# Attention front of a three-stage transformer block on one core: first pair's inputs in pieces, zero matmuls at the launch, last output tile in two column halves

## The chip, the cores and the metric

One core of one Trainium2 chip runs the whole program. The metric is the device time of one launch in microseconds (us). The kernel before has a median of 515.27 us over 3 runs (513.85 to 515.84). A difference of less than 0.5% (2.6 us) can't be told from no change by a measurement of this kernel.

## The reference

Three stages, in float32, with batch 2, 8 heads, 768 tokens and head size 64 (512 channels):

```python
# 1: attention. Local band of +-15 tokens, and 24 block summaries (32 tokens each)
k_sum = k.reshape(B, H, nb, block, D).max(axis=3)
v_sum = v.reshape(B, H, nb, block, D).mean(axis=3)
scores_l = scale * q @ k.T                     # kept only where |i - j| < 16
scores_s = scale * q @ k_sum.T + log(block)
a = softmax([masked scores_l, scores_s]);  x = a @ [v, v_sum]
# 2: token mixing of low rank, then a dense layer pair
u = x + (x.T @ U @ V).T;  y = u + relu(u @ w_ch1) @ w_ch2
# 3: mixed with the token before, then gated
xk = mu_k * y + (1 - mu_k) * y_prev;  xr = mu_r * y + (1 - mu_r) * y_prev
out = sigmoid(xr @ w_r) * (relu(xk @ w_k) ** 2 @ w_v)
```

## The kernel before, in words

**Engines.** TensorE (PE) multiplies, ScalarE (ACT) and VectorE (DVE) move and transform, GpSimd (POOL) builds tables and windows, SyncE (SP) issues nearly all loads and stores. Each engine has one program in a written order, and waits on semaphores. Nothing reorders it but the waits.

**Attention.** A pair is two heads of one batch (8 pairs; 4 of the first batch). Its inputs are the transposed queries `qt` (384 KB), transposed padded keys `kT` (400 KB), transposed values `vT` (384 KB) and value windows `vwin` (580 KB), in 3 buffers each (`vT`: 2). Its 768 tokens are cut into 12 windows of 64. A unit `v` is four of these windows (3 units a pair, 12 for the first batch, `NU`). For each unit: `scores(v)` (L755, 16 matmuls of 64x64 weights and 120 columns: 96 band columns and 24 summaries), `masked_max(v)` on DVE (L555), `exps(v)` on ACT (L409), `transpose_p(v)` on PE (L790), `copy_PT(v)` on ACT (L415), `times_v(v)` on PE (L797) and `normalise(v)` on DVE (L588).

**What each pair needs beside that.** `kwin` holds each window's 96 key columns and 24 block maxima. For pair 0 ACT copies it: all 12 windows in one instruction (L431) as soon as `kT` has landed, then the block maxima into all 12 (L434), which DVE computes in `block_max(0)` (L541). For later pairs POOL does both (`windows`, L325; `summaries`, L330). The block means of the values: DVE sums `vT` in `block_sum(p)` (L549), PE turns the sums (`block_sums`, L786), DVE writes the means (`means`, L570), and POOL spreads them into all 12 windows of `vwin` (`spread`, L353), after which `times_v` of that pair may start. PE's `block_sums(0)` goes into a column range of the score bank of unit 1, so it stands at the head of `scores(1)` (table `MEANS_AT`, L34).

**Order on DVE** (L606 on): block_max(0), block_sum(0), masked_max(0), masked_max(1), means(0), block_max(1), masked_max(2), block_sum(1), normalise(0), means(1), masked_max(3), normalise(1), masked_max(4), normalise(2), block_max(2), masked_max(5), normalise(3), block_sum(2), masked_max(6), split_mix(0), normalise(4), means(2), masked_max(7) and so on. **Order on PE** (L855 on): waits for the identity, scores(0), scores(1), transpose_p(0), scores(2), transpose_p(1), scores(3), times_v(0), transpose_p(2), block_sums(1), times_v(1), scores(4) and so on; in the round v=4 u_times_x(0) is added, and in the round v=5 times_v(4), a wait for split_mix(0) and block_sums(2) stand ahead of transpose_p(5), three `turn_x` and scores(7).

**Order of the loads.** SP's queue (L224 on): kT0, vT0, kT1, vwin0, vT1, vwin1, kT2, qt2, U, V, mu, vT2, vwin2, kT3 and so on. ACT's queue, beside it: the first 256 columns of qt0 (L405), its other 512 (L406), and all of qt1 (L407). The load of vT2 waits for `block_sum(0)`.

**After attention of the first batch**, the dense stages run on PE without a gap: attention of the second batch is woven between the first stage's matmuls. Products are made from high and low halves: `split3` (L747) issues three matmuls for each 128 rows of the sum.

**Last stage** (L969 on): four chunks k of 384 tokens, each in three token tiles t of 128. For each tile, `split3` over 8 row blocks, 24 matmuls of 128x128 weights and 512 columns, into a PSUM bank (7, 4, 5), then one DVE multiplication with the gate (L737), then one store of 256 KB from SP (L285); SP waits for all stores at the end (L287).

Of the kernel before, what the change touches and what calls it, by code (L numbers as in the profile page):

```python
# [8 lines left out]
C = H * D  # L9
# [14 lines left out]
VC = 2 * D + 1  # L24
NBUF = 3
UNITS = 3
NU = UNITS * PAIRS
# [5 lines left out]
PB, VB = 5, 6  # L33
MEANS_AT = {1: 0, 12: 4, 13: 5, 16: 6, 19: 7}  # L34
MEANS_STEP = {2: 1, 5: 2, 8: 3}
# [44 lines left out]
def build(nc, qT, kT_in, vT_in, vw_in, Um, V4_in, mu_in, wp, out):  # L80
# [3 lines left out]
    with ExitStack() as ctx:  # L84
# [53 lines left out]
        spread_done = sem("spread_done")  # L138
        q0_in, small_in, mu_ok = sem("q0_in"), sem("small_in"), sem("mu_ok")
        kmax_done, ksum0_done, ksum_done, vm_done = sem("kmax_done"), sem("ksum0_done"), sem("ksum_done"), sem("vm_done")  # L140
# [13 lines left out]
        gate_done, res_done = sem("gate_done"), sem("res_done")  # L154
        out_done = [sem(f"out_done{j}") for j in range(3)]

        def need(eng, s, n):
# [33 lines left out]
        def _(sp):  # L191
            def load_k(p):
                need(sp, kmax_done, p - NBUF + 1)
                need(sp, kw_done, p - NBUF)
                if p == NBUF:
                    sp.wait_ge(kw0_done, 1)
                sp.dma_start(kT[p % NBUF][:, :], kT_in[p]).then_inc(k_in[p % NBUF], 16)
# [28 lines left out]
            load_k(1)  # L226
            load_v(0)
            load_vT(1)
            load_v(1)
# [50 lines left out]
            for b in range(B):  # L280
                for c in range(2):
                    for t in range(3):
                        sp.wait_ge(res_done, 6 * b + 3 * c + t + 1)
                        r0 = S * b + CH * c + 128 * t
                        sp.dma_start(out_rows[r0:r0 + 128, :], res[:, t, :]).then_inc(out_done[t], 16)  # L285
            for t in range(3):
                sp.wait_ge(out_done[t], 64)  # L287

        @block.gpsimd
        def _(pool):  # L290
            nc.gpsimd.memset(wide[:, :], 0.0).then_inc(pool_step, 1)
            nc.gpsimd.memset(ident[:, :], 0.0).then_inc(pool_step, 1)
# [59 lines left out]

            def spread(p, before, count):  # L353
# [4 lines left out]
                src = bass.AP(a.tensor, a.offset, [list(a.ap[0]), [0, NW], list(a.ap[1])])  # L358
                nc.gpsimd.tensor_copy(vwin[p % NBUF][BAND:EPS_ROWS, :, :], src).then_inc(spread_done, 1)
                pool.wait_ge(spread_done, p + 1)  # L360

# [42 lines left out]
        def _(act):  # L404
            act.dma_start(qt[0][:, 0:4 * HALF], qT[0, :, 0:4 * HALF]).then_inc(q0_in, 16)  # L405
            act.dma_start(qt[0][:, 4 * HALF:S], qT[0, :, 4 * HALF:S]).then_inc(q_in[0], 16)  # L406
            act.dma_start(qt[1][:, :], qT[1]).then_inc(q_in[1], 16)  # L407

# [17 lines left out]
            def u_keep(b, d, c, src, n):  # L426
                act.wait_ge(xv_done, n)
                nc.scalar.activation(x_out(b, d, c), src, ACT.Copy).then_inc(yt_done, 1)

            act.wait_ge(k_in[0], 16)  # L430
            nc.scalar.activation(kwin[0][:, :, 0:BAND], windows_of(0), ACT.Copy).then_inc(kw0_done, 1)  # L431
            act.wait_ge(kmax_done, 1)
            a = kmax[0][:, :]
            nc.scalar.activation(kwin[0][:, :, BAND:COLS], bass.AP(a.tensor, a.offset, [list(a.ap[0]), [0, NW], list(a.ap[1])]),  # L434
                                 ACT.Copy).then_inc(ksum0_done, 1)
            exps(0)
# [103 lines left out]
        def _(dve):  # L540
            def block_max(p):  # L541
                dve.wait_ge(k_in[p % NBUF], 16 * (p // NBUF + 1))
                need(dve, ksum_done, p - 2)
                if p == 2:
                    dve.wait_ge(ksum0_done, 1)
                x = kT[p % NBUF][:, WINDOW:WINDOW + S].rearrange("c (n r) -> c n r", r=BLOCK)
                nc.vector.tensor_reduce(kmax[p % 2][:, :], x, AX.X, ALU.max).then_inc(kmax_done, 1)
# [22 lines left out]
            def means(p):  # L570
                dve.wait_ge(means_done, p + 1)
                dve.wait_ge(zero_ok, 1)
                need(dve, spread_done, p - NBUF + 1)
# [147 lines left out]
            for k in range(4):  # L721
# [11 lines left out]
                for t in range(3):  # L733
                    dve.wait_ge(g_done, 14 * k + 11 + t + 1)
                    dve.wait_ge(gate_done, 3 * k + t + 1)
                    need(dve, out_done[t], 16 * k)
                    nc.vector.tensor_tensor(res[:, t, :], bank(V_BANK[t]), gate[:, t, :], ALU.mult).then_inc(res_done, 1)  # L737

        @block.tensor
        def _(pe):  # L740
# [14 lines left out]
            def scores(v):  # L755
# [6 lines left out]
                if v == 1:  # L762
                    pe.wait_ge(q_in[0], 16)
                if u == 0 and p > 0:
                    pe.wait_ge(q_in[p % NBUF], 16 * (p // NBUF + 1))
                    pe.wait_ge(kw_done, p)
                    pe.wait_ge(ksum_done, p)
# [29 lines left out]
            def times_v(v):  # L797
                p, u = divmod(v, UNITS)
                pe.wait_ge(pt_done, v + 1)
                if u == 0:  # L800
                    pe.wait_ge(ones_ok, p + 1)
                    pe.wait_ge(spread_done, p + 1)
                need(pe, xn_done, v)
# [165 lines left out]
            for k in range(4):  # L969
# [18 lines left out]
                for t in range(3):  # L988
                    if t > 0:
                        pe.wait_ge(gate_done, 3 * k + t)  # L990
                    a = slice(128 * t, 128 * t + 128)
                    rows = []
                    for f in range(8):
                        w = slice(512 * (f % 2), 512 * (f % 2) + 512)
                        rows.append((h_hi[:, f, a], h_lo[:, f, a], m2_hi[:, 6 + f // 2, w], m2_lo[:, 6 + f // 2, w]))
                    split3(bank(V_BANK[t]), rows).then_inc(g_done, 1)

# [45 lines left out]
```

## Time and profile before

| | us |
|---|---|
| median of 3 runs (lowest, highest) | 515.27 (513.85, 515.84) |
| profiled execution, its own time | 512.3 |
| its span, first to last instruction | 510.5 |
| outside the span | 1.8 |
| PE busy | 497.6 (97%) |
| DVE, ACT, POOL busy | 255.0, 202.0, 44.3 |

How to read it: the span is the time from the first to the last instruction, the rest lies around it. All durations below come from this one execution, which is 3.0 us faster than the median of the timed runs. An instruction's duration contains its way through the pipeline, so the step from one matmul to the next is shorter than a matmul's duration.

### The profile page before, as it was taken

How to read it: one execution, taken by the hardware profiler on the slowest of the kernel's cores; microseconds unless marked ns; L12 is line 12 of the kernel's file. 1: busy time of each engine (PE TensorE's matmuls, PEld its weight loads, DVE VectorE, ACT ScalarE, POOL GpSimd, SP SyncE). 2: the span in 40 equal slices, each digit the busy share in tenths (PEclk: the TensorE clock that was granted, in tenths of full speed). 3: DMA queues.
4: the chain of work that ended last, by engine and by line, in shares of the span. 5: the costliest groups of instructions: out<-in, count | busy, mean ns of one | idle time of the engine just before them, and what ended most of it. 6: DMA issues, size and time to landing. Idle time of an engine off the chain costs nothing.

```text
span 510.5 us, 8498 instructions
## 1 busy us (share of the span) xinstructions
PE 497.6 (97%) x3400; PEld 462.8 (91%) x3400; DVE 255.0 (50%) x593; ACT 202.0 (40%) x401; POOL 44.3 (9%) x61
## 2 busy tenths in 40 slices
PE   4899999999999999999999999999999999999997
PEld 3679999999999999999999999999889889989985
DVE  5786654645445355354453544775534643552501
ACT  5585531532442244240431413554723632551410
POOL 5693310301000000000000000000000000000000
PEclk9999999999999999999999999999999999999999
DMA  8998432111112022132231331300010010001001
GB/s 281 351 290 255 151 107 89 44 51 73 43 41 83 1 84 79 42 126 84 83 123 42 126 123 43 123 1 0 1 42 22 1 38 25 1 21 42 0 1 62
DMA packets 12871, 40.83 MB, mean 80 GB/s; under 512 B 1696, under 2 KB 1824, under 8 KB 12832
## 3 DMA queue, kind: packets, MB, share of 16 engines
q1 hardware_dynamic: 12400, 39.50, 23.8%
q10 hardware_dynamic: 432, 0.79, 0.4%
q8 instruction: 27, 0.44, 0.4%
q14 instruction: 12, 0.10, 0.1%
HBM read 37.13 MB, written 3.15 MB: 79 GB/s over the span
## 4 chain that ended last, share of the span: by engine, by line
PE 91%; DMA 4%; DVE 2%; ACT 1%; issue 1%; SPq 0%; ACTq 0%; DVEq 0%
PE ps L742 88%; DMA vT<-in_vT 4%; PE ps L794 2%; PE ps L745 1%; DVE u_lo L706 1%; ACT xa L504 1%; DVE xa L700 1%; ACT P L413 0%; DVE P L563 0%; ACT m_hi L484 0%; DVE vsum L553 0%; ACT PT L420 0%; DVE scratch L737 0%; DVE mixr L585 0%; DVE yT L668 0%
## 5 line engine op out<-in xcount | busy, mean ns | idle before, releaser
L742 PE MATMUL ps<-u_hi,w_hi 128*128 128x384 f32 x256 | 87.4, 341 | 0.0
L742 PE MATMUL ps<-h_hi,w_hi 128*128 128x384 f32 x256 | 87.1, 340 | 0.0
L742 PE MATMUL ps<-h_hi,w_lo 128*128 128x384 f32 x256 | 85.9, 335 | 0.0
L742 PE MATMUL ps<-h_lo,w_hi 128*128 128x384 f32 x256 | 85.9, 335 | 0.0
L742 PE MATMUL ps<-u_hi,w_lo 128*128 128x384 f32 x256 | 85.9, 335 | 0.0
L742 PE MATMUL ps<-u_lo,w_hi 128*128 128x384 f32 x256 | 85.9, 335 | 0.0
L467 ACT ACTIVATE h_hi<-ps 128x384 fp32r<-128x384 f32 x64 | 31.4, 491 | 117.3 <-PE ps L742 117.1
L663 DVE SCALAR_TENSOR_TENSOR h_lo<-ps,h_hi 128x384 fp32r<-128x384 f32 x64 | 35.7, 557 | 67.5 <-ACT h_hi L467 67.4
L668 DVE TENSOR_TENSOR yT<-ps,yT 128x384 f32<-128x384 f32 x64 | 35.5, 555 | 53.9 <-PE ps L742 53.9
L742 PEld LDWEIGHTS ps<-u_hi,w_hi 128*128 128x128 f32 x256 | 48.1, 188 | 1.8 <-issue 1.5
L742 PEld LDWEIGHTS ps<-h_hi,w_hi 128*128 128x128 f32 x256 | 48.0, 188 | 1.5 <-issue 1.5
L742 PEld LDWEIGHTS ps<-u_lo,w_hi 128*128 128x128 f32 x256 | 48.1, 188 | 0.0
L742 PEld LDWEIGHTS ps<-h_lo,w_hi 128*128 128x128 f32 x256 | 48.1, 188 | 0.0
L742 PEld LDWEIGHTS ps<-h_hi,w_lo 128*128 128x128 f32 x256 | 48.0, 188 | 0.0
L742 PEld LDWEIGHTS ps<-u_hi,w_lo 128*128 128x128 f32 x256 | 48.0, 188 | 0.0
L742 PE MATMUL ps<-u_hi,m_hi 128*128 128x384 f32 x128 | 43.1, 336 | 0.7 <-DVE yT L668 0.7
L484 ACT ACTIVATE w_hi<-wraw 128x1024 fp32r<-128x1024 f32 x30 | 31.7, 1056 | 29.8 <-PE ps L742 29.8
L682 DVE TENSOR_TENSOR w_lo<-wraw,w_hi 128x1024 fp32r<-128x1024 f32 x30 | 36.8, 1225 | 13.3 <-ACT w_hi L484 13.1
L742 PE MATMUL ps<-u_hi,m_lo 128*128 128x384 f32 x128 | 43.0, 336 | 0.0
L742 PE MATMUL ps<-u_lo,m_hi 128*128 128x384 f32 x128 | 43.0, 336 | 0.0
L413 ACT ACTIVATE P<-P,nmax 128x120 f32<-128x120 f32 x96 | 30.0, 386 | 26.2 <-DVE nmax L563 26.2
L742 PE MATMUL ps<-m_hi,h_lo 128*128 128x512 f32 x96 | 37.8, 394 | 0.0
(88 smaller groups left out, 733.8 us busy)
## 6 DMA issues: line engine op xcount, KB each, us to landing
wraw<-in_w SPq DMA_DIRECT2D x42, 512.0 KB, 3.5
vwin<-in_vw SPq DMA_DIRECT2D x8, 580.5 KB, 11.0
kT<-in_kT SPq DMA_DIRECT2D x8, 400.0 KB, 8.2
vT<-in_vT SPq DMA_DIRECT2D x8, 384.0 KB, 10.9
out<-scratch SPq DMA_DIRECT2D x12, 256.0 KB, 2.0
qt<-in_qT SPq DMA_DIRECT2D x6, 384.0 KB, 11.2
qt<-in_qT ACTq DMA_DIRECT2D x1, 384.0 KB, 8.9
U<-in_U SPq DMA_DIRECT2D x1, 384.0 KB, 12.0
```

The costliest lines, as they stand in the source:

```text
L413: nc.scalar.activation(p, p, ACT.Exp, bias=nmax[v % 3][:, k:k + 1], scale=-1.0).then_inc(e_done, 1)
L467: nc.scalar.activation(h_hi[:, g, :], bank(BANK[g], CH), ACT.Relu).then_inc(hhi_done, 1)
L484: nc.scalar.activation(part_dst(kind, j, b, Q, True), wraw[:, (n - 1) % 2, :], ACT.Copy)\
L504: nc.scalar.activation(xa[:, p % 2, 0, :], mixed_in(b, c, p)[0], ACT.Copy, scale=mu[:, p // DC, 0, p % DC:p % DC + 1])\
L663: nc.vector.scalar_tensor_tensor(out=h_lo[:, g, :], in0=acc, scalar=0.0, in1=h_hi[:, g, :].bitcast(f32), op0=ALU.max, op1=ALU.subtract).th ...
L668: nc.vector.tensor_tensor(x_out(b, d, c), acc, x_out(b, d, c), ALU.add).then_inc(drained, 1)
L682: nc.vector.tensor_tensor(part_dst(kind, j, b, Q, False), wraw[:, (n - 1) % 2, :], part_dst(kind, j, b, Q, True).bitcast(f32), ALU.subtrac ...
L700: nc.vector.scalar_tensor_tensor(out=xa[:, p % 2, 1, :], in0=mixed_in(b, c, p)[1], scalar=mu[:, p // DC, 1, p % DC:p % DC + 1], in1=xa[:, ...
L706: nc.vector.tensor_tensor(mixed_out(u_lo, p), xa[:, p % 2, 1, :], mixed_out(u_hi, p).bitcast(f32), ALU.subtract)\
L742: return nc.tensor.matmul(o, lhsT, rhs, start=start, stop=stop)
L745: return nc.tensor.matmul(o, x, ident[:, :], start=start, stop=False, is_transpose=True)
L794: last = nc.tensor.transpose(ps[0:COLS, 512 * PB + 128 * k:512 * PB + 128 * k + 128], P[v % 3][:, k, :], ident[:, :])
```

## The change

1. At the launch POOL first writes zeros to a 128x128 part of `xnat`; PE then multiplies these by themselves 10 times into the bank of the later block means, and no longer waits for the identity before scores(0).
2. ACT builds pair 0's `kwin` in four instructions: windows 0 to 7, their summaries, windows 8 to 11, their summaries. scores(0) and scores(1) wait for the first two only, scores(2) for all.
3. `block_sums(0)` moves from the head of scores(1) to behind it, into another bank (`means_bank(0)` is bank 7).
4. The spread of pair 0's means is cut in two POOL copies: windows 0 to 3, and, behind `summaries(1)` and `ones(0)`, windows 4 to 11. times_v(0) waits for the first, times_v(1) for both.
5. On DVE masked_max(3) goes ahead of normalise(0) and means(1).
6. qt1 comes in two pieces: columns 0 to 255 from ACT's queue, 256 to 767 from SP's, between vwin0 and vT1. scores(3) waits for the first, scores(4) for the second.
7. The last tile (k=3, t=2) is computed as columns 0 to 255 into bank 5 and then 256 to 511 into bank 6 (24 matmuls each), with two DVE multiplications and two stores.

The diff, cut to its core (left out: the new semaphores, the count of the spread's steps, and the renumbered waits on `kw0_done`, `ksum0_done` and `spread_done`):

```diff
+WARM = 10
-MEANS_AT = {1: 0, 12: 4, 13: 5, 16: 6, 19: 7}
+MEANS_AT = {12: 4, 13: 5, 16: 6, 19: 7}
 def means_bank(p):
+    if p == 0:
+        return x_bank(0, 0)
 def means_before(v):
     steps = sum(1 for at in MEANS_STEP if at + 2 <= v)
-    return steps + sum(1 for at in MEANS_AT if at < (v - 1 if v < NU + 1 else v))
+    return (steps + 1 if steps else 0) + sum(1 for at in MEANS_AT if at < (v - 1 if v < NU + 1 else v))
@@ SP
             load_k(1)
             load_v(0)
+            sp.dma_start(qt[1][:, 4 * HALF:S], qT[1, :, 4 * HALF:S]).then_inc(q_in[1], 16)
             load_vT(1)
...
-                        sp.dma_start(out_rows[r0:r0 + 128, :], res[:, t, :]).then_inc(out_done[t], 16)
+                        if (b, c, t) == (B - 1, 1, 2):
+                            sp.dma_start(out_rows[r0:r0 + 128, 0:256], res[:, t, 0:256]).then_inc(out_done[t], 16)
+                            sp.wait_ge(res_done, 13)
+                            sp.dma_start(out_rows[r0:r0 + 128, 256:C], res[:, t, 256:C]).then_inc(out_done[t], 16)
@@ POOL
+            nc.gpsimd.memset(xnat[:, 0, 0:128], 0.0).then_inc(warm_ok, 1)
             nc.gpsimd.memset(wide[:, :], 0.0).then_inc(pool_step, 1)
...
             windows(1)
-            spread(0, kw_done, 1)
+            spread(0, kw_done, 1, 0, 4)
             summaries(1)
             ones(0)
+            spread(0, ones_ok, 1, 4, NW)
             ones(1)
@@ ACT
-            act.dma_start(qt[1][:, :], qT[1]).then_inc(q_in[1], 16)
+            act.dma_start(qt[1][:, 0:4 * HALF], qT[1, :, 0:4 * HALF]).then_inc(q1_in, 16)
...
             act.wait_ge(k_in[0], 16)
-            nc.scalar.activation(kwin[0][:, :, 0:BAND], windows_of(0), ACT.Copy).then_inc(kw0_done, 1)
+            first_windows(0, 8)
             act.wait_ge(kmax_done, 1)
-            nc.scalar.activation(kwin[0][:, :, BAND:COLS], ...).then_inc(ksum0_done, 1)
+            first_summaries(0, 8)
+            first_windows(8, NW)
+            first_summaries(8, NW)
@@ DVE
             block_sum(1)
+            masked_max(3)
             normalise(0)
             means(1)
-            masked_max(3)
...
-                    nc.vector.tensor_tensor(res[:, t, :], bank(V_BANK[t]), gate[:, t, :], ALU.mult).then_inc(res_done, 1)
+                    if (k, t) == (3, 2):
+                        nc.vector.tensor_tensor(res[:, t, 0:256], bank(V_BANK[t], 256), gate[:, t, 0:256], ALU.mult).then_inc(res_done, 1)
+                        dve.wait_ge(g_done, 14 * k + 11 + t + 2)
+                        nc.vector.tensor_tensor(res[:, t, 256:C], bank(6, 256), gate[:, t, 256:C], ALU.mult).then_inc(res_done, 1)
@@ PE
-            pe.wait_ge(ident_ok, 1)
+            pe.wait_ge(warm_ok, 1)
+            for _ in range(WARM):
+                mm(bank(x_bank(0, 0), 128), xnat[:, 0, 0:128], xnat[:, 0, 0:128], True, True)
             scores(0)
             scores(1)
+            pe.wait_ge(ident_ok, 1)
+            block_sums(0)
...
+                    halves = ((V_BANK[t], 0, 256), (6, 256, C)) if (k, t) == (3, 2) else ((V_BANK[t], 0, C),)
+                    for at, lo, hi in halves:
+                        if at == 6:
+                            pe.wait_ge(gate_done, 12)
+                        rows = []
+                        for f in range(8):
+                            w = slice(512 * (f % 2) + lo, 512 * (f % 2) + hi)
+                            rows.append((h_hi[:, f, a], h_lo[:, f, a], m2_hi[:, 6 + f // 2, w], m2_lo[:, 6 + f // 2, w]))
+                        split3(bank(at, hi - lo), rows).then_inc(g_done, 1)
```

## Rows read from the trace of the kernel before

**Rows 1.** The page: busy time by engine, and the DMA's tenths in 40 slices.
```profile
PE 497.6 (97%) x3400; PEld 462.8 (91%) x3400; DVE 255.0 (50%) x593; ACT 202.0 (40%) x401; POOL 44.3 (9%) x61
...
DMA  8998432111112022132231331300010010001001
```
**Rows 2.** The chain that ended last, in order of time: start, length, what.
```profile
6.69 13.91 DMA vT<-in_vT
...
341.27 166.01 PE ps L742 x816
```
**Rows 3.** Timeline, 20 to 45 us: start, length, engine, line, operation, [idle before, releaser].
```profile
20.62 0.95 DVE L553 TENSOR_REDUCE vsum<-vT 128x24 f32<-128x768 f32 x1 [0.20 <-DMA vT<-in_vT]
...
22.97 0.40 PE L742 MATMUL ps<-ident,vsum 128*24 128x128 f32 x2 [0.20 <-DVE mixr L585]
```
**Rows 4.** Stretches of time: busy PE, PEld, DVE, ACT, POOL, clock, DMA share, GB/s.
```profile
2.00:6.00 4.00, 0.17 (x4) 0.20 (x8) 1.24 (x2) 2.78 (x3) 3.03 (x12) 1.00 1.00 371
6.00:10.00 4.00, 4.00 (x50) 2.66 (x53) 2.85 (x19) 2.28 (x8) 1.14 (x1) 1.00 1.04 303
...
18.00:20.60 2.60, 2.48 (x54) 1.83 (x53) 2.38 (x12) 1.91 (x6) 1.39 (x3) 1.00 1.00 283
```
**Rows 5.** Timeline, 0 to 22 us, columns as in the third group.
```profile
0.91 0.20 POOL L292 MEMSET ident<- 128x128 f32 x1
...
4.19 1.16 ACT L431 ACTIVATE kwin<-kT 128x1152 f32<-128x1152 f32 x1 [0.76 <-DMA kT<-in_kT]
4.19 0.95 DVE L547 TENSOR_REDUCE kmax<-kT 128x24 f32<-128x768 f32 x1 [4.19 <-DMA kT<-in_kT]
...
5.26 0.43 ACT L434 ACTIVATE kwin<-kmax 128x288 f32<-128x288 f32 x1
...
5.83 1.08 PE L742 MATMUL ps<-kwin,qt 64*64 64x120 f32 x16 [5.83 <-ACT kwin L434]
...
7.39 1.08 PE L742 MATMUL ps<-kwin,qt 64*64 64x120 f32 x16
7.42 1.25 ACT L413 ACTIVATE P<-P,nmax 128x120 f32<-128x120 f32 x4 [1.73 <-DVE nmax L563]
...
8.40 1.11 PE L794 MATMUL ps<-ident,P 128*120 128x128 f32 x4
...
12.18 0.64 PE L742 MATMUL ps<-kwin,qt 64*64 64x120 f32 x16 [0.78 <-issue]
...
13.37 0.65 PE L794 MATMUL ps<-ident,P 128*120 128x128 f32 x4
...
13.92 0.12 POOL L323 MEMSET vwin<- 96x12 f32 x1 [1.89 <-DMA vwin<-in_vw]
...
14.71 0.28 DVE L563 CUSTOM_DVE_ANT_0 P<-ps,mask 128x120 f32<-128x120 f32 x1
```
**Rows 6.** A stretch of dense stages without a gap, columns as in the fourth group.
```profile
191.85:328.12 136.27, 136.27 (x791) 135.72 (x791) 66.81 (x94) 43.96 (x66) 0.00 (x0) 1.00 0.28 93
```
**Rows 7.** PE's timeline, 179 to 193 us.
```profile
179.69 1.47 PE L745 MATMUL ps<-ident,xnat 128*128 128x128 f32 x12
```
**Rows 8.** Timeline of the last tile, 485 us to the last instruction.
```profile
501.84 0.39 PE L742 MATMUL ps<-m_lo,h_hi 128*128 128x512 f32 x1
501.84 0.19 PEld L742 LDWEIGHTS ps<-m_hi,h_lo 128*128 128x128 f32 x1
...
506.88 0.40 PE L742 MATMUL ps<-m_hi,h_lo 128*128 128x512 f32 x1
507.31 0.69 DVE L737 TENSOR_TENSOR scratch<-ps,scratch 128x512 f32<-128x512 f32 x1 [4.80 <-PE ps L742]
```
**Rows 9.** DVE's forms over the run: busy, mean ns of one, idle before.
```profile
L668 DVE TENSOR_TENSOR yT<-ps,yT 128x384 f32<-128x384 f32 x64 | 35.5, 555 | 53.9 <-PE ps L742 53.9
```
**Rows 10.** DMA, 506 to 511 us in 40 slices, and the issue's us to landing.
```profile
GB/s 0 0 0 0 0 0 0 0 0 0 0 0 0 0 0 0 0 0 0 0 0 0 82 279 426 360 426 360 164 0 0 0 0 0 0 0 0 0 0 0
...
out<-scratch SPq DMA_DIRECT2D x1, 256.0 KB, 2.0
```

More of the change, by code:

```diff
@@ L155, in build, with spreads @@
         out_done = [sem(f"out_done{j}") for j in range(3)]
+        def spreads(p):
+            return p + 2
         def need(eng, s, n):
@@ L351, in split_part, with spread @@
                     .then_inc(wlo_done, 1)
-            def spread(p, before, count):
+            def spread(p, before, count, lo=0, hi=NW):
                 pool.wait_ge(before, count)
@@ L357, in spread @@
                 a = vm[BAND:EPS_ROWS, p % NBUF, :]
-                src = bass.AP(a.tensor, a.offset, [list(a.ap[0]), [0, NW], list(a.ap[1])])
-                nc.gpsimd.tensor_copy(vwin[p % NBUF][BAND:EPS_ROWS, :, :], src).then_inc(spread_done, 1)
-                pool.wait_ge(spread_done, p + 1)
+                src = bass.AP(a.tensor, a.offset, [list(a.ap[0]), [0, hi - lo], list(a.ap[1])])
+                nc.gpsimd.tensor_copy(vwin[p % NBUF][BAND:EPS_ROWS, lo:hi, :], src).then_inc(spread_done, 1)
+                pool.wait_ge(spread_done, spreads(p) if hi == NW else 1)
             def u_low_early(n):
@@ L428, in u_keep, with first_windows, first_summaries @@
                 nc.scalar.activation(x_out(b, d, c), src, ACT.Copy).then_inc(yt_done, 1)
+            def first_windows(lo, hi):
+                a = windows_of(0)
+                src = bass.AP(a.tensor, a.offset + HALF * lo, [list(a.ap[0]), [HALF, hi - lo], [1, BAND]])
+                nc.scalar.activation(kwin[0][:, lo:hi, 0:BAND], src, ACT.Copy).then_inc(kw0_done, 1)
+            def first_summaries(lo, hi):
+                a = kmax[0][:, :]
+                src = bass.AP(a.tensor, a.offset, [list(a.ap[0]), [0, hi - lo], list(a.ap[1])])
+                nc.scalar.activation(kwin[0][:, lo:hi, BAND:COLS], src, ACT.Copy).then_inc(ksum0_done, 1)
             act.wait_ge(k_in[0], 16)
-            nc.scalar.activation(kwin[0][:, :, 0:BAND], windows_of(0), ACT.Copy).then_inc(kw0_done, 1)
+            first_windows(0, 8)
             act.wait_ge(kmax_done, 1)
-            a = kmax[0][:, :]
-            nc.scalar.activation(kwin[0][:, :, BAND:COLS], bass.AP(a.tensor, a.offset, [list(a.ap[0]), [0, NW], list(a.ap[1])]),
-                                 ACT.Copy).then_inc(ksum0_done, 1)
+            first_summaries(0, 8)
+            first_windows(8, NW)
+            first_summaries(8, NW)
             exps(0)
@@ L572, in means @@
                 dve.wait_ge(zero_ok, 1)
-                need(dve, spread_done, p - NBUF + 1)
+                if p >= NBUF:
+                    dve.wait_ge(spread_done, spreads(p - NBUF))
                 a = vm[BAND:COLS, p % NBUF, :]
@@ L736, in _ @@
                     need(dve, out_done[t], 16 * k)
-                    nc.vector.tensor_tensor(res[:, t, :], bank(V_BANK[t]), gate[:, t, :], ALU.mult).then_inc(res_done, 1)
+                    if (k, t) == (3, 2):
+                        nc.vector.tensor_tensor(res[:, t, 0:256], bank(V_BANK[t], 256), gate[:, t, 0:256], ALU.mult).then_inc(res_done, 1)
+                        dve.wait_ge(g_done, 14 * k + 11 + t + 2)
+                        nc.vector.tensor_tensor(res[:, t, 256:C], bank(6, 256), gate[:, t, 256:C], ALU.mult).then_inc(res_done, 1)
+                    else:
+                        nc.vector.tensor_tensor(res[:, t, :], bank(V_BANK[t]), gate[:, t, :], ALU.mult).then_inc(res_done, 1)
         @block.tensor
@@ L763, in scores @@
                     pe.wait_ge(q_in[0], 16)
+                if v == 2:
+                    pe.wait_ge(kw0_done, 2)
+                    pe.wait_ge(ksum0_done, 2)
+                if v == 3:
+                    pe.wait_ge(q1_in, 16)
+                if v == 4:
+                    pe.wait_ge(q_in[1], 16)
                 if u == 0 and p > 0:
-                    pe.wait_ge(q_in[p % NBUF], 16 * (p // NBUF + 1))
+                    if p > 1:
+                        pe.wait_ge(q_in[p % NBUF], 16 * (p // NBUF + 1))
                     pe.wait_ge(kw_done, p)
@@ L801, in times_v @@
                     pe.wait_ge(ones_ok, p + 1)
-                    pe.wait_ge(spread_done, p + 1)
+                    pe.wait_ge(spread_done, spreads(p) if p > 0 else 1)
+                if v == 1:
+                    pe.wait_ge(spread_done, spreads(0))
                 need(pe, xn_done, v)
@@ L991, in _ @@
                     a = slice(128 * t, 128 * t + 128)
[L992 to L996, printed above, removed]
+                    halves = ((V_BANK[t], 0, 256), (6, 256, C)) if (k, t) == (3, 2) else ((V_BANK[t], 0, C),)
[7 more added lines that the diff above has]
+                        split3(bank(at, hi - lo), rows).then_inc(g_done, 1)
 def layouts(i):
```

10 lines of the change are left out of this document (6 added, 4 removed).

## The prediction

> **What bounds the kernel now.** I read the page first: PE is busy 97% of the span, and the DMA engines are full in the first three or four of 40 slices [rows 1]. Then the chain of waits in order of time. Most of it is PE itself, the last piece alone 166 us without a gap, but at the start stands one long piece that is no engine: the load of vT2, issued at 6.69 us and landed 13.91 us later, at 20.60 us [rows 2]. So there are three parts: a front of some 37 us in which units of attention pass from engine to engine, a body in which PE has no gap, and a tail behind PE's last matmul. The change touches the first and the third. A lead won in the front is worth something only if it still exists where PE's body begins.
>
> The timeline around 20.6 us decides that. DVE comes to block_sum(2) having waited just 0.20 us for vT2 to land. Its program order puts masked_max(6) and split_mix(0) behind it, and PE is released by split_mix(0) (mixr, L585) at 22.97 us for block_sums(2), with transpose_p(5), three turns and scores(7) queued behind that wait [rows 3]. Everything after 22.97 us thus hangs on the landing of vT2. Is this landing itself movable? The stretches say no: the 16 DMA engines are busy all the time from 2 us to 20.6 us, at 371, 303 and 283 GB/s in the ones shown [rows 4]. vT2 lands when what is queued ahead of it has landed, and the change takes no byte out of that queue.
>
> **The change part by part.** The sum is made against the profiled execution (512.3 us; 510.5 span and 1.8 around it).
>
> *Zeros and multiplications at the launch.* POOL's memset of 128x128 costs 0.20 us, as ident's does [rows 5], and shifts POOL's tables by that; the mask is first read by masked_max(0) some 7 us in, the identity now only by block_sums(0). PE starts at about 1.0 us. Four float32 transposes of 128 columns take 1.11 us early and 0.65 us later, the first 16 score matmuls 1.08 us against 0.64 us later [rows 5]; the profile gives the granted clock as 1.00, the upper of its two levels (2.4 GHz), in every stretch shown [rows 4], so the durations are what tells slow from fast. At the early pace (1.11 less one pipeline of some 0.44, by three: 0.22 us each) ten take 2.4 us, and end at 3.5 us, well ahead of scores(0) at 5.8 us: cost nothing, covered by the wait for kT0. If PE is fast when scores(0) starts, scores(0), scores(1) and the transposes of unit 0 save 0.44, 0.44 and 0.46 us. If the 2.3 us of idleness behind them undoes it, they save nothing.
>
> *kwin in pieces.* ACT's copies follow 1.16 us for 1152 columns and 0.43 us for 288 [rows 5], so 0.19 us fixed and 0.85 ns a column. Eight windows (768 columns) take 0.84 us and end at 5.03 us instead of 5.35. But the summaries need DVE's maxima, 4.19 + 0.95 = 5.14 us, and started at 5.26 us before; 192 columns take 0.35 instead of 0.43 us. scores(0) gains 0.08 us. The other two pieces (0.51 and 0.27 us) end at 6.4 us, in front of exps(0), before which ACT was idle for 1.73 us until 7.42 [rows 5]: nothing.
>
> *block_sums(0) behind scores(1).* The two matmuls with their wait for vsum lie between scores(0), which ends at 5.83 + 1.08 = 6.91 us, and scores(1), which starts at 7.39 us [rows 5]; scores(1) starts 0.5 us sooner.
>
> *Spread in two copies, masked_max(3) first.* One more fixed cost on POOL, about 0.2 us (taken from ACT's), hidden where POOL waits 1.89 us for vwin1 until 13.92 us. scores(3) ends at 12.18 + 0.64 = 12.82 us, but masked_max(3) started at 14.71 us, behind means(1) [rows 5]: up to 1.9 us sooner.
>
> *qt1 in two pieces.* ACT's queue holds 256 KB less, SP's 256 KB more ahead of vT2; one more issue on SP, as long as the others there (0.45 us), delays the issues behind it, vT2's own by up to 0.3 us, but that one spends 13.9 us in the queue [rows 2]. Since both queues are served by the same full engines, the bytes ahead of vT2 are the same: nothing. Bounds: 0 and 256 KB at 303 GB/s [rows 4], 0.87 us later; I take 0, since ACT's share, 0.79 MB before, has to be over by then either way. The Trainium skill (DMA: Bandwidth & Descriptors, on arbitration) has each DMA engine go round the queues it has work for; by that rule a lighter ACT queue gives SP's loads earlier turns but does not change when both are through, which makes the same sum.
>
> *The front's sum.* Without the gate the lead would be 0.08 + 0.44 + 0.46 + 1.9, about 2.8 us. With it, DVE waits at block_sum(2) for 3 us instead of 0.20, and what is left is 0.20 us [rows 3]. I take -0.2; ends: 0 and -2.8.
>
> *Last tile in halves.* The matmul step is 5.04 us over 22 steps between the two starts shown, 0.229 us at 512 columns [rows 8], and 136.27 / 791 = 0.172 us at 384 [rows 6]. That is 0.44 ns a column and about 4 ns fixed; at 256 columns 0.116 us. The new last start lies 47 x 0.116 behind the first, the old 23 x 0.229, and the last matmul is some 0.11 us shorter: 5.45 against 5.27, less 0.11, PE ends 0.08 us later. This needs a weight load every 0.116 us. Twelve turns, each with its own 128x128 weights, take 1.47 us, (1.47 - 0.27) / 11 = 0.109 us a step [rows 7]: it fits. The other bound is a load's whole duration of 0.19 us [rows 8]: 48 x 0.19 = 9.1 us instead of 5.5. I take +0.1, by the turns. The Trainium skill (TensorE: Matmul & The Clock Gate, back-to-back issue gap) speaks against halves: in streams of load and matmul pairs it has about 81 ns at 128 columns and 131 at 512. An estimate from that page is 64 ns fixed per matmul, so 24 more would cost 1.5 us and the tail would lose; the rows at 384 and 512 columns contradict it, with 4 ns.
>
> Behind PE: DVE's 0.69 us at 512 columns [rows 8] and 0.555 at 384 [rows 9] give 0.42 at 256, -0.27 us. The store's 256 KB move in seven slices of 0.125 us, about 0.7 us of its 2.0 to landing [rows 10]; half of that is saved, -0.35 us (ends 0 and -0.35). The first half's store is over 2.8 us before and hides. Bank 6 held gate sums that were read long before. Tail: +0.1 - 0.27 - 0.35 = -0.5.
>
> *Sum:* -0.2 - 0.5 = -0.7 us: 511.6 for the profiled execution. Against the median of the timed runs, 3.0 us above it, 515.27 - 0.7 = 514.6 us.
>
> **The rivals.**
>
> *A: the lead survives.* vT2 lands sooner than 20.6 us, or timed runs have their PE slow for longer than the profiled one, so that units and not the load set the pace. For it: the timed runs are 1.5 to 3.5 us longer than the profiled one, and something in them is slower; the gate had only 0.20 us of slack. Against: full DMA engines [rows 4]. All of it gives -2.8 - 0.5 = -3.3, 512.0 us; it decides from a landing 2 us sooner. Chance 0.16, half of it only partly (about 513).
>
> *B: the gate moves later.* The piece of qt1 in SP's queue costs vT2 its 256 KB in full, because ACT's queue was served beside it. +0.87 us at 20.6 us, all carried on, as DVE was waiting already. +0.87 - 0.5 = +0.4: 515.7 us, slower than before. It decides once vT2 lands over 0.5 us later. For it: vwin1 to vT2 all stand behind that piece. Against: the two queues draw on the same engines. Chance 0.13.
>
> *C: halves bound by weight loads.* PE's step stays at 0.19 us: +3.6 - 0.62 - 0.2 = +2.8, 518.1 us. Against it are the turns [rows 7]. Chance 0.03.
>
> *D: the zeros don't do what they are for.* PE is slow again at scores(0). The lead shrinks to about 2 us, still more than the gate lets through: 514.6 us, the same as the forecast, and counted there.
>
> **How the numbers follow.** Forecast 0.68. The range of 512.3 to 516.0 reaches to A and over B, with the timed runs' own spread of 1 us around a median; it leaves out C and part of A. The limit of 0.5% is 2.6 us: faster by more needs 512.7 us or less, most of A and a share of the forecast's scatter, 0.15; slower by more needs C, or B with scatter, 0.05; within 0.80.
>
> **What would show it.** In the new profile: ten matmuls of L742's kind ending near 3.5 us; scores(0) at 5.75 us and 0.65 us long; masked_max(3) near 11.5 us. Then, above all, DVE waiting 2 to 3 us for vT2 and block_sum(2) starting at 20.4 to 20.9 us, block_sums(2) at 22.8 to 23.0 us. At the end 48 matmuls in 5.5 to 5.6 us, DVE's last at 0.42 us, landing 1.65 us. I am wrong if block_sum(2) starts under 19.5 us, or the half matmuls step by over 0.13 us.

## The result and the profile after

The changed kernel takes 513.2 us in the median of 17 runs (511.83 to 515.51), the kernel before 515.26 us in 17 runs beside it (512.25 to 518.62). The ratio is 0.9958, 95% interval 0.9941 to 0.9975: 2.1 us faster (1.3 to 3.0), less than the 0.5% set as the limit. The forecast was 0.7 us, which lies outside that interval.

The profiled execution took 515.5 us. It is the longest of the 17, while the one of before (512.3 us) was as short as the fastest of its 17 (512.25 us): the two pages compared alone would say that the change costs 3 us. Each part can be compared by itself. The page of the changed kernel answers to [rows 1] with:

```profile
PE 504.6 (98%) x3444; PEld 469.7 (91%) x3444; DVE 255.4 (50%) x594; ACT 202.2 (39%) x403; POOL 44.7 (9%) x63
...
DMA  8997534112022021133142341400010001001001
```

PE has 44 more matmuls and 44 more weight loads than before (20 of the zeros, 24 of the halves), and stays the bound; the DMA engines are busy in the first tenth alone. Now the chain of waits of the kernel before, where PE's body begins (start, length, what), one line that wasn't shown yet:

```profile
43.16 8.17 PE ps L742 x60
```

and the same chain of the changed kernel:

```profile
3.20 11.19 DMA vT<-in_vT
...
47.22 8.17 PE ps L773 x60
...
345.34 165.69 PE ps L773 x840
```

From the body's begin to the last long piece it is 341.27 - 43.16 = 298.11 us before [rows 2] and 345.34 - 47.22 = 298.12 us after. So all that differs lies in the front, which ended at 43.2 and 47.2 us in these two executions, and in the tail.

**The tail** is read directly. Timeline of the changed kernel's end (start, length, engine, line, operation, [idle before, releaser]), then its DMA issues from 509 us on:

```profile
508.70 0.28 PE L773 MATMUL ps<-m_hi,h_lo 128*128 128x256 f32 x1
...
510.74 0.28 PE L773 MATMUL ps<-m_hi,h_lo 128*128 128x256 f32 x1
511.05 0.42 DVE L766 TENSOR_TENSOR scratch<-ps,scratch 128x256 f32<-128x256 f32 x1 [2.29 <-PE ps L773]
```

```profile
out<-scratch SPq DMA_DIRECT2D x2, 128.0 KB, 1.7
```

2.04 us for 18 steps is 0.113 us a matmul of 256 columns, as little as half of the 0.229 us at 512 [rows 8]: the weight loads keep up. From DVE's last start to the end of the span it is 513.7 - 511.05 = 2.65 us, against 510.5 - 507.31 = 3.19 us before [rows 8]: DVE's 0.69 became 0.42 us, the landing's 2.0 [rows 10] became 1.7. With 48 x 0.113 = 5.4 us in place of 24 x 0.229 = 5.5 us, the tail is 0.6 us shorter. All the traces of this case bear it out: from the start of the x60 piece to the end of the span it is 467.1 to 467.3 us in the seven with the old tail, and 466.5 to 466.7 us in six of the seven with the new one (the seventh, no_zeros, is treated below).

**The front** is another matter. The timeline of the changed kernel, the lines that answer to those of before [rows 3, 5]:

```profile
1.00 4.57 PE L773 MATMUL ps<-xnat 128*128 128x128 f32 x20 [1.00 <-POOL xnat L304]
...
5.82 1.05 PE L773 MATMUL ps<-kwin,qt 64*64 64x120 f32 x32 [0.25 <-ACT kwin L453]
...
12.77 1.13 PE L773 MATMUL ps<-vwin,PT 121*64 121x65 f32 x16
13.83 1.11 PE L833 MATMUL ps<-ident,P 128*120 128x128 f32 x4
14.41 0.95 DVE L578 TENSOR_REDUCE vsum<-vT 128x24 f32<-128x768 f32 x1 [3.20 <-DMA vT<-in_vT]
15.28 0.27 DVE L588 CUSTOM_DVE_ANT_0 P<-ps,mask 128x120 f32<-128x120 f32 x1
...
23.67 0.94 DVE L578 TENSOR_REDUCE vsum<-vT 128x24 f32<-128x768 f32 x1
```

scores(0) and scores(1) now take 1.05 us together, where scores(0) alone took 1.08 [rows 5]: in this execution the zeros do what they are for. But block_sum(1) waits 3.2 us for vT1, with masked_max(3) behind it, and PE is slow again: 1.11 us for four transposes. The stretches show it (columns as in [rows 4], the last but two is the granted clock, 0.50 being the lower level, 1.2 GHz):

```profile
10.00:14.00 4.00, 2.71 (x37) 2.08 (x38) 1.18 (x9) 1.81 (x6) 2.69 (x5) 0.77 1.04 282
14.00:18.00 4.00, 2.69 (x26) 1.73 (x28) 2.57 (x12) 1.73 (x5) 0.93 (x2) 0.50 1.02 360
18.00:22.40 4.40, 4.40 (x59) 3.34 (x60) 3.08 (x14) 1.85 (x5) 2.51 (x4) 0.50 1.06 284
```

block_sum(2) starts at 23.67 us without any wait: here the pace of PE, not vT2's landing, set the front. So one profile before and one after don't decide what the front gained in the median. The medians do: less 1.8 us outside the span and 467.2 or 466.6 us from the body's begin on, they put that begin near 46.3 us before and 44.8 us after, an estimate from these rows. The experiments ask what moved it: twelve more kernels, the unchanged one among them, each with a trace of its own and 12 timed runs.

### The profile page after: what moved, and what is told of

The parts are those of the page before. It is cut to its first block, busy times and chain, and to the rows that moved or that the text cites. A ratio compares the mean times of both kernels' runs of the same rounds, so it can differ in the third digit from the quotient of the medians.

```text
span 513.7 us, 8595 instructions
## 1 busy us (share of the span) xinstructions
PE 504.6 (98%) x3444; PEld 469.7 (91%) x3444; DVE 255.4 (50%) x594; ACT 202.2 (39%) x403; POOL 44.7 (9%) x63
## 4 chain that ended last, share of the span: by engine, by line
PE 92%; DMA 2%; DVE 2%; issue 1%; ACT 1%; SPq 0%; ACTq 0%; DVEq 0%
PE ps L773 89%; DMA vT<-in_vT 2%; PE ps L833 2%; PE ps L776 1%; DVE u_lo L732 1%; ACT xa L529 1%; DVE xa L726 1%; ACT P L428 0%; DVE P L588 0%; ACT m_hi L509 0%; ACT PT L435 0%; SPq L204 0%; DVE mixr L611 0%; DVE mixr L609 0%; DVE yT L694 0%
## 5 line engine op out<-in xcount | busy, mean ns | idle before, releaser
L509 ACT ACTIVATE w_hi<-wraw 128x1024 fp32r<-128x1024 f32 x30 | 31.7, 1056 | 29.8 <-PE ps L773 29.8
L773 PE MATMUL ps<-m_hi,h_lo 128*128 128x512 f32 (+1 forms) x104 | 39.1, 376 | 0.0
```

Of the source, the lines that this page charges most:

```text
L509: nc.scalar.activation(part_dst(kind, j, b, Q, True), wraw[:, (n - 1) % 2, :], ACT.Copy)\
L773: return nc.tensor.matmul(o, lhsT, rhs, start=start, stop=stop)
```

## The experiments

All at once, so that the traces can be compared: where PE's body begins in the profiled execution (the line x60 of the chain), stops of PE that no semaphore explains (see the last section), waits of block_sum(1) and block_sum(2) for their loads, and the timed runs.

| kernel | body begins | PE's stops | waits for vT1, vT2 | median | ratio to before (95%) | runs over 516 us |
|---|---|---|---|---|---|---|
| before (first profile) | 43.16 | none | -, 0.20 | 515.26 | | 34 of 105 |
| before_copy | 46.23 | none | 0.61, - | 513.84 | 0.9987 (0.9955 to 1.0018) | 2 of 12 |
| before_zeros | 44.73 | none | 0.78, 1.75 | 513.78 | 0.9959 (0.9933 to 0.9985) | 0 of 12 |
| before_tiny | 46.07 | none | 0.62, - | 514.71 | 0.9970 (0.9942 to 0.9998) | 0 of 12 |
| before_order | 47.97 | 1.40, 2.01 | 0.81, - | 516.94 | 1.0037 (1.0006 to 1.0067) | 9 of 12 |
| before_light | 46.28 | 0.91 | 1.58, - | 515.61 | 0.9996 (0.9965 to 1.0028) | 5 of 12 |
| order_light | 48.48 | 2.28 | 1.75, 0.78 | 516.27 | 1.0020 (0.9994 to 1.0046) | 7 of 12 |
| tail_only | 46.31 | 1.46, 1.33 | 0.47, - | 514.63 | 1.0002 (0.9979 to 1.0024) | 2 of 12 |
| changed | 47.22 | 0.32 | 3.20, - | 513.20 | 0.9958 (0.9941 to 0.9975) | 0 of 17 |
| no_zeros | 46.32 | 1.84 | 0.80, 1.12 | 514.22 | 0.9975 (0.9952 to 0.9999) | 1 of 12 |
| qt1_whole | 45.03 | none | 1.21, 1.99 | 514.15 | 0.9981 (0.9956 to 1.0005) | 0 of 12 |
| vt2_early | 43.56 | none | 1.49, - | 512.83 | 0.9962 (0.9941 to 0.9984) | 0 of 12 |
| late_sums | 44.48 | 1.04 | -, - | 513.44 | 0.9971 (0.9946 to 0.9996) | 0 of 12 |
| after_old_order | 43.58 | none | 0.87, 2.02 | 513.19 | 0.9966 (0.9937 to 0.9994) | 0 of 12 |

(Before's 105 runs are the 35 beside each of the three groups of kernels, their medians 515.47, 515.21 and 515.66. The three longest, 519.93 to 520.10 us, are in the counts and not in the ratios. Each group of kernels is compared with the 35 runs beside it, so medians of different groups are not compared directly.)

A run's record has its mean granted clock too. Of before's 34 runs over 516 us, 25 have 0.997 or less, of the other 71 only 9: most long runs are runs in which PE's clock fell for a while. In the traces of no_zeros and before_order it did so behind a stop (0.61 and 0.69 between 32 and 36 us), in that of order_light 0.68 between 36 and 40 us. But 38 of the 89 runs of the seven kernels with 40 more PE records at the launch have 0.997 or less as well, and none is over 516 us, so the fall of the clock alone does not make a run that long.

### The tail alone

```diff
+                    halves = ((V_BANK[t], 0, 256), (6, 256, C)) if (k, t) == (3, 2) else ((V_BANK[t], 0, C),)
+                    for at, lo, hi in halves:
...
```

(Left out: DVE's two multiplications and SP's two stores, as in the changed kernel.)

> The kernel before with only the last tile in two halves. Theory G (the landing of vT2 gates the front, so the front gives 0.2 us): tail 0.6 us shorter (last DVE start to end of span 2.5 instead of 3.2 us, landing 1.7 instead of 2.0), 514.7 us against before's 515.3, ratio 0.999, and the rest of the measured 2.1 us is then the front's in the timed runs. Theory T (the tail carries more than I said, through PE's body): ratio 0.996.

The ratio is 1.0002, the interval 1.1 us to each side: it holds the 0.6 us, and can't show it. The profiled execution has the same tail as the changed kernel; its body began at 46.31 us. Theory T is out by its interval. Its trace has the body begin 3 us later than the first of before, with the same program in front (timeline of PE):

```profile
29.07 0.71 PE L752 MATMUL ps<-xnat,U 128*128 128x128 f32 x4
31.24 1.16 PE L752 MATMUL ps<-xnat,U 128*128 128x128 f32 x8 [1.46 <-issue]
...
41.42 0.38 PE L752 MATMUL ps<-xnat,U 128*128 128x128 f32 x1 [1.33 <-issue]
```

These are the twelve records of u_times_x(1), with no wait in the program between them, and PE stands still for 1.46 us in their middle; before ran them in one piece (29.23 us, 1.60 us long). The second stop is in u_times_x(2). Counting PE's matmuls, weight loads and semaphore waits together, in order of time, the stops stand ahead of records 705 and 961, 256 apart.

### No zeros

```diff
-WARM = 10
+WARM = 0
```

> The changed kernel without the 10 zero matmuls (WARM = 0). Theory G (load gates): the same as the changed kernel, 513.2 us, ratio to before 0.996, although the first scores are slow again. Theory U (the pace of units sets the front in most runs): the slow first matmuls come back, 0.9 to 1.4 us longer, 514.4 us, ratio 0.998.

514.22 us, 0.9975: between the two theories, nearer to U (514.4 us), but its interval overlaps that of the changed kernel. In its trace block_sum(2) did wait 1.12 us for vT2, as theory G says, and then PE stopped for 1.84 us in u_times_x(1). This execution (516.12 us, its only run over 516) also lost 1.3 us far behind the front: from the x60 piece to the end of the span it is 468.0 us, and its chain waits 5.29 us for a load of `wraw` from 317.39 us on. A part of a difference in time can thus lie outside front and tail.

### qt1 in one piece

```diff
-            sp.dma_start(qt[1][:, 4 * HALF:S], ...).then_inc(q_in[1], 16)
-            act.dma_start(qt[1][:, 0:4 * HALF], ...).then_inc(q1_in, 16)
+            act.dma_start(qt[1][:, :], qT[1]).then_inc(q_in[1], 16)
```

(Left out: the arguments at `...`, and scores(3)'s wait, again for `q_in[1]`.)

> The changed kernel with qt1 in one piece on ACT's queue again. The profile of the changed kernel has vT1 landing at 14.4 us where before it was there by 11.7. Theory Q (SP's added 256 KB delay vT1 and vwin1, and so the front): block_sum(1) starts near 11.7 us again and the time falls by 0.5 to 1 us to about 512.5, ratio 0.9945. Theory G: vT2's landing unchanged, so the same as the changed kernel, 0.996.

vT1 was waited for until 12.87 us, not 11.7, and the time is 514.15 us: theory Q's gain isn't there. With the piece in SP's queue four other traces have block_sum(1) at 11.5 to 12.3 us, the changed kernel's 14.4 us is the exception; the nine traces with qt1 whole have it at 11.7 to 13.5 us. Nor did all keys arrive alike here (kT0 at 4.95 us, 4.1 to 4.3 elsewhere), so a landing of one trace is no price. The zeros did not help in this execution: scores(0) and scores(1) took 1.88 us together, the same as in no_zeros.

### vT2 early

```diff
             load_q(2)
+            load_vT(2)
             sp.dma_start(U4[:, :, :], Um).then_inc(small_in, 16)
...
-            load_vT(2)
```

> The changed kernel with the load of vT2 ahead of U, V and mu in SP's order. Theory G (the gate is vT2's landing): it lands 772 KB earlier, at 300 GB/s 2.5 us, and the time falls by 1 to 2 us to about 511.7, ratio 0.993. Theory U: DVE is not waiting for vT2 in most runs, the same as the changed kernel, 0.996.

The gate is gone in its trace (block_sum(2) at 20.73 us, no wait, with a granted clock of 0.57 between 16 and 20 us), and the body begins at 43.56 us. The median of 512.83 us is the lowest of all, but the ratio of 0.9962 is nearly the changed kernel's, and its interval leaves theory G's 0.993 out: what vT2 gates is worth less than the 1 to 2 us of that theory.

### Before, unchanged, a second trace

> The kernel before, unchanged. Two traces with the same front program ended it at 43.2 us (page of before) and 46.3 us (tail only), the second with two stops of PE of 1.5 us inside u_times_x(1) and u_times_x(2), at records 256 apart, where no semaphore is waited for. Theory F (fetch: PE's next block of instructions comes late through the full DMA engines): a typical trace shows one or two such stops, each ending 1 to 2 us after a 16 KB packet of the queue q8, and the span is 511 us plus the stops. Theory N (plain noise of the loads): the difference is spread over many small waits. Ratio 1.000 either way, which tells what 5 rounds can resolve.

No stop in it, and still the body begins 3.07 us later than in the first profile. PE's timeline of this trace:

```profile
12.46 1.08 PE L742 MATMUL ps<-kwin,qt 64*64 64x120 f32 x16 [0.45 <-issue]
...
14.53 1.11 PE L794 MATMUL ps<-ident,P 128*120 128x128 f32 x4
...
17.19 1.08 PE L742 MATMUL ps<-kwin,qt 64*64 64x120 f32 x16
...
19.74 1.11 PE L794 MATMUL ps<-ident,P 128*120 128x128 f32 x4
```

Scores at 1.08 us and transposes at 1.11 us, where the first profile had 0.64 at 12.18 us and 0.65 at 13.37 [rows 5]: PE stayed slow until past 20 us, although it was busy for 14.8 of the 16 us from 6 to 22, and DVE reached block_sum(2) at 23.40 us and did not have to wait for vT2. So PE's slow start ended before 11 us in one execution and past 20 us in another of the same kernel. This is neither theory F nor N, and it is what the zeros bear on. The copy's ratio, 0.9987 (0.9955 to 1.0018), also shows what 12 runs resolve: some 0.3% to each side.

### The zeros alone

```diff
+            nc.gpsimd.memset(xnat[:, 0, 0:128], 0.0).then_inc(warm_ok, 1)
...
+            pe.wait_ge(warm_ok, 1)
+            for _ in range(10):
+                mm(bank(x_bank(0, 0), 128), xnat[:, 0, 0:128], xnat[:, 0, 0:128], True, True)
             pe.wait_ge(ident_ok, 1)
```

> The kernel before with the zeros and the 10 multiplications at the launch, nothing else. Theory G (load gates decide): 515.3 us, ratio 1.000, block_sum(2) waits up to 1 us longer for vT2. Theory U (slow first matmuls matter in most runs): 0.9 to 1.2 us faster, ratio 0.998. If PE's clock falls again in a later pause, part of it is lost.

0.9959: of all single edits this is the one that reaches the whole change's ratio. The unchanged copy, timed beside it, came to a median of 513.84 us against 513.78, however, so only the 35 runs of before tell the two apart, not the copy's 12. PE in its trace:

```profile
1.00 4.63 PE L743 MATMUL ps<-xnat 128*128 128x128 f32 x20 [1.00 <-POOL xnat L291]
5.87 1.08 PE L743 MATMUL ps<-kwin,qt 64*64 64x120 f32 x16 [0.24 <-ACT kwin L435]
...
7.21 0.64 PE L743 MATMUL ps<-kwin,qt 64*64 64x120 f32 x16
```

PE is slow in scores(0), as in rival D, and fast from scores(1) on. The lead then runs into vT2, which was late here:

```profile
21.72 0.95 DVE L554 TENSOR_REDUCE vsum<-vT 128x24 f32<-128x768 f32 x1 [1.75 <-DMA vT<-in_vT]
```

### As many instructions, no work

```diff
-                mm(bank(x_bank(0, 0), 128), xnat[:, 0, 0:128], xnat[:, 0, 0:128], True, True)
+                mm(bank(x_bank(0, 0), 1)[0:32, :], xnat[:, 0, 0:32], xnat[:, 0, 0:1], True, True)
```

> The kernel before with the zeros and 10 matmuls of 32 rows of weights and one column in place of the ten of 128x128: the same number of PE instructions as before_zeros, hardly any work. Theory C (the zeros work through PE's clock): the gain of before_zeros (ratio 0.9959) is gone, 515.2 us, ratio 1.000, the first 32 score matmuls at 1.08 us for 16. Theory B (they work by shifting the borders of PE's instruction blocks by 40): the gain stays, 513.8 us, ratio 0.996.

Theory C holds for the clock. For the time neither is settled. PE is as slow as in the copy of before:

```profile
1.00 1.22 PE L743 MATMUL ps<-xnat 128*32 128x1 f32 x20 [1.00 <-POOL xnat L291]
5.94 1.08 PE L743 MATMUL ps<-kwin,qt 64*64 64x120 f32 x16 [3.71 <-ACT kwin L435]
...
17.05 1.08 PE L743 MATMUL ps<-kwin,qt 64*64 64x120 f32 x16
...
19.59 1.11 PE L795 MATMUL ps<-ident,P 128*120 128x128 f32 x4
```

so it is the work of the zeros that raises the clock sooner. (In five of the six traces with the full zeros PE is fast from scores(1) on at the latest; in none of the eight others is it before 9 us.) But 0.9970 isn't 1.000 either (the interval ends at 0.9998), the body begins at 46.07 us without a stop, and none of the 12 runs is over 516 us, where before has 34 of 105. That holds for every kernel with 40 more PE records at the launch: none of their 89 runs, seven kernels, the changed one among them. Of the 72 runs of the six other kernels 26 are over 516 us, two of them of the copy.

### The order alone

```diff
             block_sum(1)
+            masked_max(3)
             normalise(0)
             means(1)
-            masked_max(3)
```

> The kernel before with masked_max(3) ahead of normalise(0) and means(1), nothing else. Theory G: the lead of up to 1.9 us is lost at vT2's landing, ratio 1.000, block_sum(2) waits 1 to 2 us. Theory U: it survives in part, 1 us faster, ratio 0.998.

Neither: it is 0.37% slower (0.06 to 0.67%). Its trace has two stops, ahead of records 449 and 705:

```profile
23.57 0.68 PE L742 MATMUL ps<-vwin,PT 121*64 121x65 f32 x15 [1.40 <-issue]
...
33.16 1.80 PE L742 MATMUL ps<-xnat,U 128*128 128x128 f32 x8 [2.01 <-issue]
```

### Sums later

```diff
-            block_sum(1)
             masked_max(3)
+            block_sum(1)
...
-            block_sum(2)
             masked_max(6)
             split_mix(0)
+            block_sum(2)
```

> The changed kernel with block_sum(1) behind masked_max(3) and block_sum(2) behind masked_max(6) and split_mix(0) on DVE. Theory G (vT1 and vT2 gate DVE): both waits (3.2 us for vT1 in the changed kernel's trace, 1 to 2 us for vT2 in two others) stop holding masked_max(3) and masked_max(6); 1 to 1.5 us faster than the changed kernel, 511.9 us, ratio to before 0.993. Theory F (fetch stops and the clock decide what is left): 513 us, 0.996, as the changed kernel.

513.44 us, as theory F has it. Both of DVE's waits are gone, but block_sum(2) at 22.95 us now holds PE's block_sums(2), which waits 1.17 us for it until 24.04 us, and PE had stopped for 1.04 us until 20.29 us. The gate changed its place.

### Lighter loads, in both orders

```diff
+                if n < 5:
+                    sp.wait_ge(wzero_ok, 1)
+                    sp.dma_start(wraw[:, (n - 1) % 2, 0:64], src[:, 0:64]).then_inc(w_in[(n - 1) % 2], 16)
+                    return
...
+            nc.vector.memset(wraw[:, :, :], 0.0).then_inc(wzero_ok, 1)
```

(The second kernel has masked_max(3) moved too. DVE's memset takes 1.76 us and ends at 3.00 us, ahead of its wait for kT0.)

> The kernel before with the first four weight parts loaded only in their first 64 of 1024 columns (the rest is zero, so this leaves out part of the first layer's product), 1.9 MB less between 13 and 40 us. Theory F (PE's instruction blocks come late through full DMA engines): no stops inside u_times_x(1) and (2), 16 KB packets of q8 at least 2 us ahead of the border, 1 to 1.5 us faster in the median, 513.9 us, ratio 0.997. Theory K (the slow clock of the first 10 to 22 us is all of it): ratio 1.000.

> before_order with the same four light loads. before_order was 0.4% slower than before, with stops of PE of 1.4 and 2.0 us at the borders of two instruction blocks. Theory F: the order loses only because PE comes to the borders sooner than the blocks; with light loads it is as fast as before_light or faster, ratio 0.997. Theory O (the order itself costs, by what it puts behind masked_max(3)): it stays 0.4% above before_light, ratio 1.001.

The stops are still there, 0.91 and 2.28 us. The test was blunter than meant: with parts 1 and 2 light, what stood behind them in the queue moved up, and up to 32 us the engines were as full as ever (before_light):

```profile
28.00:32.00 4.00, 3.73 (x61) 2.66 (x59) 3.93 (x19) 4.00 (x14) 3.43 (x5) 1.00 1.08 327
32.00:36.00 4.00, 3.11 (x35) 2.65 (x36) 2.12 (x13) 1.92 (x7) 3.73 (x5) 1.00 0.48 116
```

The stop at the first border past 30 us thus tells nothing against theory F; at the next one, at 41.4 and 43.6 us and with engines half idle, neither trace has one. That the order costs was not settled: 1.0020 against 0.9996, the intervals overlap.

### The changed kernel in the old order

```diff
-            masked_max(3)
             normalise(0)
             means(1)
+            masked_max(3)
```

> The changed kernel with masked_max(3) behind normalise(0) and means(1) again. Theory O: 0.3 to 0.4% faster than the changed kernel, 511.7 us, ratio 0.992. Theory G: the lead is lost at vT1's and vT2's landing in either order, the same as the changed kernel, 513.2 us, ratio 0.996.

513.19 us, the same as with the new order: theory G here. Its trace is the forecast's picture with nothing in the way, PE fast from scores(0) on and no stop, and shows the gate at its clearest:

```profile
11.47 0.95 DVE L578 TENSOR_REDUCE vsum<-vT 128x24 f32<-128x768 f32 x1 [0.87 <-DMA vT<-in_vT]
...
21.05 0.95 DVE L578 TENSOR_REDUCE vsum<-vT 128x24 f32<-128x768 f32 x1 [2.02 <-DMA vT<-in_vT]
```

The body begins at 43.58 us, 0.4 us later than in the first profile of before, which had slow first matmuls and the old kwin. No version was shown to beat the changed kernel.

## Why the prediction was right, and where it was not

**Right in sign and range, short in size.** 513.2 us lies in 512.3 to 516.0 and 1.4 us under the forecast of 514.6; -0.42% is in the 0.80 given to "within 0.5%". 2.1 us were gained (1.3 to 3.0), 0.7 forecast. The tail alone earns the sign. That the range held is in part luck: its lower end was there for rival A and for scatter, and 513.2 us is rival A's partial form ("about 513"), to which 0.08 was given.

**The tail:** forecast -0.5, read off the trace -0.6 us. The step came out at 0.113 us, not 0.116, DVE at 0.42 us as worked out, the landing at 1.7 us for 1.65. Rival C, and with it the 1.5 us estimated from the Trainium skill's page, are out.

**The gate at vT2** is real: six traces show block_sum(2) waiting, 0.20 to 2.02 us. It isn't fixed, as "Is this landing itself movable? The stretches say no" had it: in these six vT2 landed anywhere from 20.4 to 22.4 us, and where DVE came at 20.42 us it waited 0.20 us in one (before) and 1.99 us in another (qt1_whole). In the shortest executions the front seems to have gained nothing, as the forecast says: the lowest runs are 511.83 us after and 512.25 before, apart by no more than the tail. Moving the gate away (vt2_early, late_sums) brought no measurable gain. Of the signs listed for the front none stands in the changed kernel's own trace: masked_max(3) began at 15.28 us, not near 11.5, block_sum(2) at 23.67 us without a wait, block_sums(2) at 27.03 us. The trace of after_old_order, with block_sum(2) at 21.05 us behind 2.02 us of waiting, is the nearest to them.

**The step that fell short** is "I take -0.2" for the front. It was read from one execution in which DVE had 0.20 us of slack, and I knew that it was 3.0 us faster than the median. 2.1 less the tail's 0.6 leaves 1.5 us (0.7 to 2.4) for the front. The median execution of before has its body begin near 46.3 us, as the copy's (46.23), not at 43.16. There PE is slower, or stops, DVE comes to block_sum(2) later than vT2 does (23.40 us in the copy), and a lead is not lost at the gate. That such executions are the common ones is worked out from the times, not seen in traces. It is rival A's second half ("timed runs have their PE slow for longer than the profiled one"); A had 0.16 in all, and what spoke for it, timed runs 1.5 to 3.5 us longer, deserved more than the single trace against it. The lead itself was added up short: "about 2.8 us" leaves out the 0.44 us of scores(1) and the 0.5 us of block_sums(0), both worked out just before, without a reason.

**The zeros** were put at nothing twice: rightly as a cost, and also as a gain, which the gate was to swallow. The time they take was misread: one float32 matmul is two records on PE, so the ten are 20 records of 0.23 us and end at 5.6 us, not 3.5; PE waits 0.25 us more for kwin, so they are still hidden, by a margin of 0.2 us instead of 2.3. As the forecast says, the granted clock of 1.00 in [rows 4] tells nothing of the first microseconds, where PE is slow by its durations. In before_zeros they alone gave 0.9959 (0.9933 to 0.9985), with the reserve on the copy made above. Rival D was real in qt1_whole, and for scores(0) in before_zeros.

**The order:** "up to 1.9 us sooner" for masked_max(3). On before it lost 0.37%, for a reason not shown, on the changed kernel it made no difference that these runs can show.

**qt1 in two pieces:** taken as nothing, with 0.87 us later as the bound (rival B). block_sum(1) began anywhere from 11.5 to 14.4 us with the pieces and from 11.7 to 13.5 us without; no cost and no gain can be told from the timed runs.

**Still open:** how much of the 1.5 us is the clock and how much the 40 records that shift the borders of PE's instruction blocks; before_tiny has the second without the first, at 0.9970 against 0.9959 for both, and the intervals overlap. What delays a block was not shown either. The kwin and spread pieces were not tried alone.

## What to carry to other kernels

Before a sum is made against one profiled execution, ask where among the timed runs it stands; a wait of 0.2 us in one of the fastest may be absent in the others. Take a second trace of the unchanged kernel before trusting a front: here it had a different bottleneck. Time a copy of the unchanged kernel too: it says how much a ratio of 12 runs is worth. And when a change adds instructions to a long unrolled stream while loads saturate the DMA engines, try the same number of idle instructions as a control.

## What was not expected of the hardware

**PE stops at the borders of its instruction blocks.** In six kernels the trace has PE idle for 0.91 to 2.28 us inside a group of matmuls without a semaphore, always ahead of record 449, 705 or 961 of PE's stream (waits counted in), and in the changed kernel for 0.32 us ahead of 449. The DMA queue q8 carries 27 packets of instructions over the run, 0.44 MB. From 28.4 to 29.8 us of tail_only, just ahead of the stop that ends at 31.24 us, it shows one of them (packets, MB, share):

```profile
q8 instruction: 1, 0.02, 5.5%
```

The first profile of before has the packet for the same border between 24.4 and 25.6 us, it reaches the border at 29.66 us, and there is no stop:

```profile
q8 instruction: 1, 0.02, 5.3%
```

The Trainium skill (Runtime: NRT & Kernel Launch, instruction fetch mechanics) says that an engine's instructions come in blocks of 16 KiB, 256 instructions, through a DMA queue of its own, and that crossing a border is mostly hidden. The traces agree with the block's size; with "hidden" only while the block comes early: 1.46 us were lost where it came 4 us later.

The other traces make this a pattern, theory F's mechanism. In all nine stops PE goes on 1.2 to 1.6 us behind the end of the packet that belongs to the border, if the first packet after 10 us is taken for 449's, the next for 705's and so on (tail_only: 29.72 and 31.24 us; order_light: 31.98 and 33.59; late_sums: 18.78 and 20.29). In the 33 crossings of these three borders without a stop PE passes 1.4 us or more behind it. The packet for 705 begins 2.4 to 8.1 us after PE has crossed 449, with the DMA engines full. Five of the seven traces without the 40 extra records stop at 705, none of the seven with them: there PE needs 8.3 to 10.2 us from 449 to 705, and without them 7.5 to 8.6 us (up to the stop, where there is one), so the packet has longer to come. The traces thus say how 40 idle records can save time; that this is what before_tiny gained they don't prove.

**The clock after idleness.** After the zeros PE was fast from scores(1) on at the latest in five of six traces, and only from 9.84 us on in the sixth (qt1_whole). In the changed kernel's trace it then stood idle for 0.73 us until 10.13 us, for ACT's copy, and for 1.16 us until 11.94 us, for kwin's summaries of the next pair; scores(3), which follows, is slower already (0.89 us for 16, where 0.64 is fast), and the granted clock is 0.77 from 10 to 14 us and 0.50 from there to 22.4 us. The long wait for vT1 came after the fall. Without zeros, or with idle instructions in their place, PE stayed slow to about 10 us in six traces and past 20 us in two (before_copy, before_tiny). Why one execution leaves the slow start at 10 us and another past 20 was not shown.
